# Row tiles for the 64-row half of a product, with three units open in six PSUM banks

**Profile.** One profiled execution on the slowest core, in us unless ns is written; L12 is line 12 of the kernel. 1 busy time (PEld: TensorE's weight loads), 2 busy tenths in 40 slices (PEclk: granted clock), 3 DMA queues, 4 the chain that ended last, 5 costly groups with the idle time before them and its releaser, 6 DMA issues.

```text
span 1327.0 us, 19813 instructions
## 1 busy us (share of the span) xinstructions
PE 1321.3 (100%) x5864; PEld 1093.1 (82%) x5864; DVE 1050.6 (79%) x1545; ACT 577.9 (44%) x929; POOL 0.7 (0%) x6
## 2 busy tenths in 40 slices
PE   9999999999999999999999999999999999999999
PEld 7888888888888888888888888888888888888887
DVE  9898888788887778887788777888878888777854
ACT  5534444353534434444344444444434344343433
POOL 0000000000000000000000000000000000000000
PEclk9999999999999999999999999999999999999999
DMA  6110222211222212222122221122221222212111
GB/s 186 67 49 12 49 56 54 57 30 35 54 51 59 47 18 54 49 60 48 17 54 47 60 51 33 37 48 58 53 52 18 48 56 54 49 17 47 19 24 24
DMA packets 219105, 63.23 MB, mean 48 GB/s; under 512 B 208720, under 2 KB 213712, under 8 KB 219080
## 3 DMA queue, kind: packets, MB, share of 16 engines
q1 hardware_dynamic: 218740, 62.44, 20.5%
q10 hardware_dynamic: 340, 0.49, 0.1%
HBM read 38.84 MB, written 12.58 MB: 39 GB/s over the span
## 4 chain that ended last, share of the span: by engine, by line
PE 99%; DVE 0%; DMA 0%; ACT 0%; issue 0%
PE up_ps L912 66%; PE y_ps L965 33%; PE turn_ps L978 0%; PE up_ps L978 0%; DMA gen<-in_weight_gen_dram 0%; DVE acc L253 0%; PE turn_ps L890 0%; PE up_ps L1030 0%; DVE y_rem L868 0%; ACT y_last L551 0%; DVE h_lo L684 0%; PE y_ps L893 0%; DVE taps L613 0%; DVE top L597 0%; DVE top L564 0%
## 5 line engine op out<-in xcount | busy, mean ns | idle before, releaser
L680 DVE TENSOR_TENSOR hid<-up_ps,sig 128x512 f32<-128x512 f32 x384 | 265.4, 691 | 237.9 <-ACT sig L465 123.5
L470 ACT CAST h_hi<-hid 128x512 fp32r<-128x512 f32 x384 | 238.4, 621 | 483.3 <-DVE hid L680 483.2
L465 ACT ACTIVATE sig<-up_ps 128x512 f32<-128x512 f32 x384 | 229.7, 598 | 245.2 <-PE up_ps L912 244.7
L965 PE MATMUL y_ps<-h_hi,w_parts 128*128 128x512 f32 x1152 | 324.3, 390 | 0.3 <-DVE h_lo L684 0.3
L912 PE MATMUL up_ps<-a_hi,w_hi 128*128 128x512 f32 x768 | 299.0, 389 | 0.0
L912 PE MATMUL up_ps<-a_rem,w_hi 128*128 128x512 f32 x768 | 298.9, 389 | 0.0
L912 PE MATMUL up_ps<-a_hi,w_lo 128*128 128x512 f32 x768 | 298.8, 389 | 0.0
L912 PE MATMUL up_ps<-a_rem,w_lo 128*128 128x512 f32 x768 | 298.8, 389 | 0.0
L912 PE MATMUL up_ps<-a_lo,w_hi 128*128 128x512 f32 x768 | 298.3, 389 | 0.0
L684 DVE TENSOR_TENSOR h_lo<-hid,h_hi 128x512 fp32r<-128x512 f32 x384 | 264.1, 688 | 26.2 <-ACT h_hi L470 17.0
L965 PEld LDWEIGHTS y_ps<-h_hi,w_parts 128*128 128x128 f32 x1152 | 215.8, 188 | 46.2 <-DVE h_lo L684 1.4
(11 more groups left out here) (77 smaller groups left out, 367.8 us busy)
## 6 DMA issues: line engine op xcount, KB each, us to landing
x_in<-in_x_dram SPq DMA_DIRECT2D x30, 960.0 KB, 4.8
out_dram<-back_main SPq DMA_DIRECT2D x496, 16.0 KB, 1.8
turned_main<-flip_main SPq DMA_DIRECT2D x464, 16.0 KB, 1.8
out_dram<-back_rem SPq DMA_DIRECT2D x248, 16.0 KB, 1.4
turned_rem<-flip_rem SPq DMA_DIRECT2D x232, 16.0 KB, 1.8
gen<-in_weight_gen_dram SPq DMA_DIRECT2D x15, 224.0 KB, 4.7
w_raw<-in_moe_w_out_dram SPq DMA_DIRECT2D x2, 576.0 KB, 6.1
x_in<-in_x_dram SPq DMA_DIRECT2D x2, 384.0 KB, 4.5
```

Source lines behind the costliest of these rows:

```text
L465: act.activation(sig[k % 2][:], gate_ps(k)[:], ACT.Sigmoid).then_inc(sig_done, 1)
L470: act.copy(h_hi[k % HB][:], hid[k % 2][:]).then_inc(h_hi_done, 1)
L680: dve.tensor_tensor(hid[k % 2][:], val_ps(k)[:], sig[k % 2][:], ALU.mult).then_inc(hid_done, 1)
L965: mm = pe.matmul(y_bank(i, rem), w2_parts[:, j, part], h[:], start=(j == 0 and h is hi and part != 1), stop=(j == FC - 1 and h is lo))
```

**Starting point.**

- time, median of 3 runs: 1329.5 us (1328.91 to 1330.03)
- the profiled execution's own time: 1328.86 us
- its span in the profile: 1327.0 us
- TensorE busy (PE matmul): 1321.3 us, 5864 instructions
- TensorE weight loads (PEld): 1093.1 us
- VectorE (DVE) busy: 1050.6 us
- ScalarE (ACT) busy: 577.9 us
- granted TensorE clock: 1.00 of full speed, 0.99 in the last 47 us

**Reference program.**

```python
# stage 1: a causal convolution over 7 tokens, whose taps are a softmax per token and head
w = np.exp(weight_gen - np.max(weight_gen, axis=-1, keepdims=True))
w = w / (np.sum(w, axis=-1, keepdims=True) + 1e-09)
x_unf = x_pad[:, np.arange(S)[:, None] + np.arange(K)[None, :], :].reshape(B, S, K, H, group)
a = np.einsum('bshk,bskhg->bshg', w, x_unf).reshape(B * S, D)        # 16384 x 192
# stage 2: a gated layer, d_model 192, d_ff 1536
gate = 1.0 / (1.0 + np.exp(-(a @ w_gate)))
return ((gate * (a @ w_val)) @ w_out).astype(np.float32)
```

**Change tried.** From tile 3 on (`grouped`), units come in groups of three. TensorE runs the first four of the five up products of gate and val for all three units into six banks (three of `up_ps`, `turn_ps`, and the first two of `y_ps`), then the fifth ones as three pairs: gate's over partitions 0 to 63, val's over 64 to 127, each at a tile position of its own, so that each multiplies only the 64 rows of w_lo by the high part of the remainder. Before, the fifth product had 128 rows: w_lo against the high and the low part of it. The products of w_lo with the low part are left out by this. `a_val` holds a second copy of the high part in partitions 64 to 127, which ScalarE writes; the wait of PE for banks, the group of downs behind each group of ups, and the single pair of y banks follow from the grouping. The blocks of the remainder are moved by DMAs that ScalarE issues, 8 a tile; the places of the convolution steps, of y's way out, of flip and of the softmax steps within a tile are moved; h_hi and h_lo have six buffers each instead of three. Tiles 0 to 2 keep the order of before. Hunks that only hand `pair` on are left out.

```diff
@@ -39,7 +39,9 @@
     REM = D - P
 
     GROUPS = [(0, 2), (2, 4), (4, 8), (8, FC)]
-    HB = 3
+    HB = 6
+    GROUP = 3
+    OPEN_FROM = 3
     CONV = 2 * K
     SMAX = 4
 
...
@@ -128,11 +133,17 @@
 
         y_last_bank = [turn_ps, up_ps[1]]
 
-        def gate_ps(k):
-            return up_ps[2 * k % 3]
-
-        def val_ps(k):
-            return up_ps[(2 * k + 1) % 3]
+        open_ps = [up_ps[0][:], up_ps[1][:], up_ps[2][:], turn_ps[:], y_ps[:, 0], y_ps[:, 1]]
+
+        def grouped(pair, i):
+
+            return not static(pair) or 2 * pair + i >= OPEN_FROM
+
+        def gate_ps(pair, k):
+            return open_ps[2 * (k % GROUP)] if grouped(pair, k // FC) else up_ps[2 * k % 3][:]
+
+        def val_ps(pair, k):
+            return open_ps[2 * (k % GROUP) + 1] if grouped(pair, k // FC) else up_ps[(2 * k + 1) % 3][:]
 
         x_loaded = [sem(f"x_loaded{i}") for i in range(2)]
         first_x_loaded = [sem(f"first_x_loaded{i}") for i in range(3)]
...
@@ -217,6 +228,10 @@
 
             return y_ps[:, 2 * i + rem]
 
+        def y_of(pair, i, rem):
+
+            return y_bank(1 if grouped(pair, i) else i, rem)
+
         def w2_place(part):
 
             return [(slice(0, P), w2_parts[:, :, part]), (slice(P, D), w2_parts[:, :, 2, part * REM:(part + 1) * REM])]
...
@@ -371,12 +386,6 @@
                         sp.dma_start(turned_main[c * BLK:(c + 1) * BLK].rearrange("p (b q j) -> p b q j", b=TI, j=BLK)[:, :, q],
                                      flip_main[q * BLK:(q + 1) * BLK].rearrange("p (b c j) -> p b c j", b=TI, j=BLK)[:, :, c])\
                             .then_inc(main_landed, 16)
-                sp.wait_ge(flip_done, 2 * n + 2)
-                for q in range(P // BLK):
-                    for c in range(REM // BLK):
-                        sp.dma_start(turned_rem[c * BLK:(c + 1) * BLK].rearrange("p (b q j) -> p b q j", b=TI, j=BLK)[:, :, q],
-                                     flip_rem[q * BLK:(q + 1) * BLK].rearrange("p (b c j) -> p b c j", b=TI, j=BLK)[:, :, c])\
-                            .then_inc(rem_landed, 16)
 
             def pair_steps(pair):
 
...
@@ -445,7 +454,8 @@
                         act.copy(a_hi[i][:], turned_main[:]).then_inc(a_hi_done, 1)
                     else:
                         act.wait_ge(rem_landed, 16 * REM_DMAS * (n + 1))
-                        act.copy(a_rem[i][0:REM], turned_rem[:]).then_inc(a_hi_done, APARTS - 1)
+                        act.copy(a_val[i][REM:P], turned_rem[:]).then_inc(a_hi_done, 1)
+                        act.copy(a_rem[i][0:REM], turned_rem[:]).then_inc(a_hi_done, 1)
                     return
                 act.wait_ge(turned, 4 * pair + 2 * i + half + 1)
                 bank = turn_bank(pair, i, half)
...
@@ -459,10 +469,19 @@
                         act.copy(swapped(a_rem[i][rows, :], low),
                                  bank[rows, 0:N // 2].rearrange("p (m n) -> p m n", m=2)).then_inc(a_hi_done, 1)
 
-            def sigmoid(s, k):
+            def shuffle_rem(pair, i, q):
+
+                act.wait_ge(a_lo_done, APARTS * (2 * pair + i))
+                act.wait_ge(flip_done, 2 * dma_tile(pair, i) + 2)
+                for c in range(REM // BLK):
+                    act.dma_start(turned_rem[c * BLK:(c + 1) * BLK].rearrange("p (b q j) -> p b q j", b=TI, j=BLK)[:, :, q],
+                                  flip_rem[q * BLK:(q + 1) * BLK].rearrange("p (b c j) -> p b c j", b=TI, j=BLK)[:, :, c])\
+                        .then_inc(rem_landed, 16)
+
+            def sigmoid(pair, s, k):
 
                 act.wait_ge(gate_done, s + 1)
-                act.activation(sig[k % 2][:], gate_ps(k)[:], ACT.Sigmoid).then_inc(sig_done, 1)
+                act.activation(sig[k % 2][:], gate_ps(pair, k), ACT.Sigmoid).then_inc(sig_done, 1)
 
             def hidden_hi(s, k):
                 act.wait_ge(hid_done, s + 1)
...
@@ -517,26 +536,34 @@
                     s = 2 * FC * pair + k
                     there = k < 2 * FC or not last
                     if there:
-                        sigmoid(s, k)
+                        sigmoid(pair, s, k)
                     if first and k in (2, 3, 4, 5):
                         w1_parts_hi(k)
                     if first and k % FC == FC - 1:
                         for half in range(2):
                             a_parts_hi((k + 1) // (2 * FC), (k + 1) // FC % 2, half)
                     exp_at = EXP_AT_FIRST if first else EXP_AT
-                    if k == exp_at and not last:
+                    if k == exp_at and not last and not grouped(pair, 0):
                         exp(pair + 1)
                     if there:
                         hidden_hi(s, k)
+                    if k == GROUP - 1 and not last and grouped(pair, 0):
+                        exp(pair + 1)
                     if k % FC == 1 and there:
                         copy_y(pair, k // FC - 1)
                     if first and k == 4:
                         w2_parts_hi(1)
-                    for half in range(0 if first else 2):
-                        if k == turn_at(pair, half):
-                            a_parts_hi(pair, 1, half)
-                        elif k == FC + turn_at(pair, half) and not last:
-                            a_parts_hi(pair + 1, 0, half)
+                    for i in range(0 if first else 2):
+                        if i == 1 and last:
+                            continue
+                        flip_at = FLIP_AT if grouped(pair, i) else FLIP_AT_SECOND
+                        for n in range(2):
+                            if k == FC * i + flip_at + 1 + n:
+                                for q in range(2 * n, 2 * n + 2):
+                                    shuffle_rem(pair + i, 1 - i, q)
+                        for half in range(2):
+                            if k == FC * i + (PARTS_AT if grouped(pair, i) else turn_at(pair, half)):
+                                a_parts_hi(pair + i, 1 - i, half)
 
             tiles(0, False)
             tiles(1, False)
...
@@ -750,7 +777,8 @@
 
             FIRST_FILL = [("w2", 0, 0), ("w1", 2, 2), ("w1", 3, 3), ("w1", 5, 4), ("w2", 6, 1), ("w1", 8, 5)]
 
-            STEADY_LATE, STEADY_EARLY = [0] * 8 + [1, 1, 1, 2], [2, 2, 2, 1, 2]
+            STEADY_LATE, STEADY_EARLY = [0] * 7 + [1, 2, 2, 2, 2], [2, 0, 1, 2]
+            Y_EARLY = {1: (0, 1), 3: (2,)}
             LATE = sum(STEADY_LATE)
             FIRST_LATE, SECOND_EARLY = [0] * 10 + [2, 2], [2, 2, 2, 2, 2]
 
...
@@ -797,13 +825,16 @@
                     second = static(pair) and (pair, i) == (1, 0)
                     for n in placed(SECOND_EARLY, j, sum(FIRST_LATE)) if second else placed(STEADY_EARLY, j, LATE):
                         yield "conv next", n
-                if j in Y_AT:
+                if grouped(pair, i):
+                    for step in Y_EARLY.get(j, ()):
+                        yield "y", step
+                elif j in Y_AT:
                     yield "y", Y_AT.index(j)
-                if j == 5 and (i == 0 or there(1)):
+                if j == (FLIP_AT if grouped(pair, i) else FLIP_AT_SECOND) and (i == 0 or there(1)):
                     yield "flip", 0
                     yield "flip", 1
                 if i == 0 and there(1):
-                    for step in {5: (0,), 6: (1, 2), 7: (3,)}.get(j, ()):
+                    for step in {5: (0, 1), 6: (2, 3)}.get(j, ()):
                         yield "softmax", step
                 if i == 1 and there(2):
                     if j == 6:
...
@@ -894,42 +925,52 @@
                                           attn_rem[:, 2 * m:2 * m + 2].rearrange("p i d -> p (i d)"), ident[:])
                 mm.then_inc(turned, 1)
 
-            def up_half(s, i, k, g, terms=range(5)):
+            def up_half(pair, s, i, k, g, terms=range(5)):
 
                 j = k % FC
                 cols = slice(j * P, (j + 1) * P)
-                ps = gate_ps(k) if g == 0 else val_ps(k)
+                ps = gate_ps(pair, k) if g == 0 else val_ps(pair, k)
                 operands = ((w1_hi[:, 0, g, cols], a_hi[i]), (w1_lo[:, 0, g, cols], a_hi[i]),
                             (w1_hi[:, 0, g, cols], a_lo[i]), (w1_hi[:, 1, g, cols], a_rem[i]),
                             (w1_lo[:, 1, g, cols], a_rem[i]))
                 if terms[0] == 0:
-                    if g == 0:
-                        wait(pe, hid_done, s - 1)
+                    if not grouped(pair, k // FC):
+                        if g == 0:
+                            wait(pe, hid_done, s - 1)
+                        else:
+                            wait(pe, sig_done, s)
+                    elif static(pair) and (pair, k) in ((1, FC), (1, FC + 1)):
+                        if g == 0:
+                            pe.wait_ge(hid_done, s - 1)
+                        else:
+                            pe.wait_ge(sig_done, s)
+                    elif static(pair) and (pair, k) == (1, FC + 2):
```

(126 more changed lines are left out.)

**After the run.** The edit saved 0.98% of the run time.

The changed kernel took 1316.43 us (median of 4 runs, 1316.07 to 1316.70) against 1329.47 us before: ratio 0.9902, 95% interval 0.9891 to 0.9914. That is 13.0 us faster, where 47 us were forecast, and 0.4 us above the upper end of the stated range, 1316 us.

A forecast was written before the change was run, and what follows sets the result against it. TensorE was taken to bound the kernel: 79 us saved by the pairs, less 32 us (13 for weight loads, 19 for drains at shape changes), gives 47 us saved and 1282 us. Range 1252 to 1316 us.

The forecast's parts named there:

- What bounds the kernel: Whole kernel: TensorE bounds it, owning 99% of the chain that ended last and busy in all 576.00 us of the steady stretch.
- A pair streams as one: Fifth up products, tile 3 on: two 64-row tiles stream at once, removing one 0.227 us matmul a unit, 79 us in all.
- the rival of 1367 us: At the pairs: halves run one after the other, each shape change costs its drain, 38 us added; chance of slower 0.14.
- The count of units: From tile 3 on: 29 tiles of 12 units, 348 matmuls of 0.227 us saved, 79 us.
- Weight loads, 13 us charged: At each pair: two 0.19 us loads in sequence would take 53 us; a quarter charged, as loads may overlap the other tile's matmul.
- Change of shape, 19 us charged: Twice in each of 116 groups: a full drain would cost 0.16 us, 38 us in all; half charged.
- Waits of the other engines, nothing charged: VectorE needs 2.72 us a unit, gets about 3.27, so fits; ScalarE's eight 0.48 us issues a tile may delay a sigmoid.
- The single y pair: At the y banks: the single pair is emptied during a group of ups, over 5 us.

**Why the prediction was wrong.**

**The main cause of what was measured.** 47 us were forecast and 13.0 us came. The pairs of 64-row tiles run at once and save what they should, three matmuls of 0.227 us in each of 115 groups of three units, 78 us. But TensorE changes its shape twice in a group, from full 128-row matmuls to the tiles and back, and that takes back 0.43 us a group, 50 us in all; ScalarE's issues of four DMAs behind unit 6 take another 13 us. With the pairs put back to full 128-row matmuls and all else kept, the kernel took 1332.96 us; with a change of shape for each unit instead of each three, 1401.07 us; with those four issues and their transfers left out, 1303.30 us. The sum: 78.2 - 49.8 - 13.1 = 15.3 us; the 13.0 us measured leave 2.3 us, of which some 1.7 us lie in the passage from the old order to the groups, in tile 3, where TensorE waits once, 1.23 us from one start to the next, for the y banks that become up banks.

**What bounds the kernel: right.** It was said that TensorE sets the end before and after. Its busy share is 99% after, and the time follows its slots.

**A pair streams as one: right.** The premise was 0.227 us for both halves. The halves start together, and so do their two weight loads; a pair in the middle of a row costs 0.232 us; running all pairs twice added 69.4 us, which is 0.70 us in each of 115 groups, 80 us, less some 11 us of waits that vanish. So the rival of 1367 us, the two halves one after the other, is out. The Trainium skill, "TensorEngine Tiling (Array Packing)", section "Key Properties", says that tiles load weights and multiply independently of each other; by that rule the second load costs nothing, and the trace agrees.

**The count of units: slightly off.** 29 whole tiles, 348 units, were counted; the first three units of tile 3 still run the old way, so it is 345, 0.7 us less.

**Weight loads, 13 us charged: wrong.** The step took the two loads of 0.19 us of a pair as partly in sequence. They are shown starting together, and the third pair costs 0.23 us, so this term, as it was meant, was zero. The loads do cost something in another place, behind each change of shape (next step).

**Change of shape, 19 us charged: the step that failed most.** The prediction took 0.16 us, what a matmul is shown to run beyond the next one's start, as the full cost of one change, two changes a group, and half of that. Measured is 0.43 us for the two: even its stated bound of 38 us was too low, by 12 us. It had one part of the cost where the rows show two. The step into a new shape takes 0.09 to 0.10 us more than 0.227, and then the second step in the new shape takes 0.11 us more again. The Trainium skill, "TensorEngine Tiling (Array Packing)", section "Key Properties", says that a change of the tiling mode drains the engine; the 0.32 us shown from the last full matmul to the first pair agree with it. The kernel with a change for each unit shows both parts again, at 0.41 us by the starts around one pair and 0.43 us by the length of a group. The second part goes with a weight load that is no longer hidden: a load starts with the matmul ahead of its own as long as the shape stays, and behind a change together with its own. The same 0.11 us follows where no shape changes but a load waited for a bank (at one such place the next matmul starts 0.34 us later). Twice 0.11 us in 115 groups is an estimate of 25 us, half of the 50; this division is read from the rows, and no run takes the two parts apart.

**Waits of the other engines, nothing charged: missed.** The prediction named the danger, that eight issues at 0.48 us each may hold up a sigmoid (0.65 us each was measured), and gave it no price, because VectorE's average of 2.72 us a unit fitted into 3.27. Averages hid it. Banks are freed in bursts of three units, a sigmoid stands behind the issues ahead of it, and 2.6 us of issues between the split of unit 6 and the sigmoid of unit 7 left VectorE standing for 1.54 us just ahead of its densest stretch, units 8 to 11 with two convolution steps each. The debt reached TensorE one and two groups later as 0.25 us waits for a bank; 13.1 us came back when the four issues were left out, most in the groups of all tiles and some 2 us at the passage in tiles 2 and 3. That run leaves out their transfers as well; but in the changed kernel no copy waits for a landing of them, while its sigmoids wait 65.0 us for issues. That VectorE's load helps to carry the debt on shows in the kernel with its sums cut to a quarter, 1310.77 us: the waits of the groups of units 9 to 11 hardly changed (5.0 to 4.3 us) and the later ones shrank from 6.6 to 2.2 us.

**The single y pair: right.** It was said to empty during a group of ups. With the four issues behind unit 6 gone all later groups take 9.95 us, so it costs nothing but the one wait at the passage, where 0.84 us stand idle.

**The range.** Against the forecast of 1282 us, 31 us more for the shapes, 13 us for the issues and 3 us for passage and count, less the 13 us wrongly charged to the loads, make up the 34 us. The prediction does not say what its upper end of 1316 us is made of; it was missed by 0.4 us, and no term of its sum is for waits of the other engines.

**What to carry to other kernels.**

Packing two half-height products into row tiles saves a whole matmul for each pair, but a change of shape there and back costs here about two matmuls (0.43 us against 0.227), so a single pair between full products loses (1401.07 us with each pair alone, 1332.96 with none) and three pairs in a row keep a third of the gain: gather as many as the free banks allow. When a tighter group leaves engines to work in bursts, look at what an in-order queue does between two links of the chain, DMA issues above all: put them where that engine waits anyway, as the four behind unit 5 are, which disturb nothing once the other four are gone, and do not judge by busy shares. No run here moved the other four to such a place. Moving them to a queue that is already filled can be far worse (1379.55 us), since it is the landing that is awaited.

**What the runs showed that was not expected.**

- The change of shape has two parts, and the second comes one matmul late: steps of 0.32 and then 0.33 us into the 64-row shape, 0.32 and 0.34 us out of it, against 0.227. The late one follows a matmul whose weight load did not run ahead of it, and is seen without a change of shape too.
- Four DMA issues between blocks of 32 partitions keep ScalarE from its next instruction for 2.6 to 2.8 us, 0.65 us each, and sixteen on SyncE's queue take 10.30 us. The Trainium skill, "DMA: Bandwidth & Descriptors", section "Rules for kernel authors", says that spreading DMAs over issuing engines saves only issue time; here the place in a queue was worth more than the whole change: with the eight issues (5.09 us) behind those sixteen on SyncE's queue the kernel took 1379.55 us, with them on ScalarE's 1316.43.
- A wait of 1.5 us on VectorE, with 79% of its time busy, was still being paid 13 us later, in the group after the next.
